# Delta-rule attention ahead of two dense mixers: the old state's keys in three narrow products and one subtraction

## The edit

`old_keys` multiplied the keys' high part with the state's high part and rest at once (96 columns, high result in columns 0 to 47, rest result in columns 48 to 95), then the keys' rest with the state's high part (48 columns). It now makes three products of 48 columns, all added up in the first 48 columns. DVE then subtracts once, in place in PSUM, where it subtracted twice, by way of `rf`. The right side of a carried unit lies in `pairs(0)` instead of `pairs(1)`.

```diff
     def right_side(u):
-        return pairs(1) if carries(u) else rf[:]
+        return pairs(0) if carries(u) else rf[:]
...
         def r_firsts(u):
             dve.wait_ge(v_in[u % 2], 16 * (u // 2 + 1))
-            need(dve, r_high, u)
-            need(dve, r_rest, u)
             dve.wait_ge(p_prod, n_carried(u + 1))
-            stt(out=rf[:], in0=pairs(0), scalar=-1.0 / UP ** 2, in1=vf[u % 2][:], op0=ALU.mult, op1=ALU.add).then_inc(r_first, 1)
-
-        def r_seconds(u):
-            dve.wait_ge(r_first, n_carried(u + 1))
-            stt(out=pairs(1), in0=pairs(1), scalar=-1.0 / UP ** 2, in1=rf[:], op0=ALU.mult, op1=ALU.add).then_inc(r_second, 1)
+            stt(out=pairs(0), in0=pairs(0), scalar=-1.0 / UP ** 2, in1=vf[u % 2][:], op0=ALU.mult, op1=ALU.add).then_inc(r_first, 1)
...
             if carries(u):
-                dve.wait_ge(r_second, n_carried(u + 1))
-                r = pairs(1)
+                dve.wait_ge(r_first, n_carried(u + 1))
+                r = pairs(0)
...
             if live(n) and carries(n):
                 r_firsts(n)
-                r_seconds(n)
...
                 for n in range(HP):
-                    for i, r in enumerate(SIDES):
-                        mm(slot(b, r, n, True), kq[u % KQ][d, 0, n, 0, r:r + C],
-                           s[d, i * HP + n].rearrange("p x e -> p (x e)"), start=n == 0, stop=False, skip_group_check=True)
-                    for i, r in enumerate(SIDES):
-                        last = mm(slot(b, r, n, False), kq[u % KQ][d, 1, n, 0, r:r + C], s[d, i * HP + n, 0],
-                                  start=False, stop=True, skip_group_check=True)
+                    for a, x in ((0, 1), (1, 0), (0, 0)):
+                        for i, r in enumerate(SIDES):
+                            last = mm(slot(b, r, n, False), kq[u % KQ][d, a, n, 0, r:r + C], s[d, i * HP + n, x],
+                                      start=n == 0 and a == 0 and x == 1, stop=a == x == 0, skip_group_check=True)
```

More of the change, by code:

```diff
@@ L224, in attention @@
     zl_prod, zl_ready = m.sem("zl_prod"), m.sem("zl_ready")
-    p_prod, r_first, r_second = (m.sem(n) for n in ("p_prod", "r_first", "r_second"))
+    p_prod, r_first = m.sem("p_prod"), m.sem("r_first")
     r_ready, r_high, r_rest = (m.sem(n) for n in ("r_ready", "r_high", "r_rest"))
```

## The program it belongs to

```python
for t in range(S):
    kt, vt, bt = (k_n[:, :, t], v[:, :, t], beta[:, :, t, None])
    y[:, :, t] = np.einsum('bhd,bhde->bhe', q[:, :, t], state)
    v_old = np.einsum('bhde,bhd->bhe', state, kt)
    state = state + bt[:, :, :, None] * np.einsum('bhd,bhe->bhde', kt, vt - v_old)
x = y.transpose(0, 2, 1, 3).reshape(B, S, H * D)
x = _moe_ref(x, ...)       # x @ w_in, norm, w_spatial, gate, w_out
x = _moe2_ref(x, ...)      # theta = x @ w_theta, cos/sin, token mix, w_ch
```

## Baseline

| what | value |
|---|---|
| device time, median of 3 (lowest to highest) | 878.86 us (877.66 to 879.31) |
| the profiled execution | 878.7 us, span 876.8 us |
| PE busy, matmuls | 807.4 us (92%), 13224 |
| DVE busy | 554.9 us (63%) |
| ACT busy | 434.0 us (49%) |
| POOL busy | 343.0 us (39%) |
| chain that ended last | PE 79%, DVE 8%, issue 7%, ACT 3% |

### One profiled run, no edit

One profiled execution on the slowest core, in us unless ns is written; L12 is line 12 of the kernel. 1 busy time (PEld: TensorE's weight loads), 2 busy tenths in 40 slices (PEclk: granted clock), 3 DMA queues, 4 the chain that ended last, 5 costly groups with the idle time before them and its releaser, 6 DMA issues.

```text
span 876.8 us, 30682 instructions
## 1 busy us (share of the span) xinstructions
PE 807.4 (92%) x13224; PEld 750.9 (86%) x13224; DVE 554.9 (63%) x1088; ACT 434.0 (49%) x833; POOL 343.0 (39%) x388
## 2 busy tenths in 40 slices
PE   0778999889989888899999999999999999999998
PEld 0567877777878777679999999999999999999997
DVE  3679888888878788649436346256456745636434
ACT  4747777777767766455234233243445323334221
POOL 4767888988878786233000000000022111121220
PEclk9989999999999999999999999999999999999999
DMA  7742222222222210310000000001500100100101
GB/s 251 231 135 69 69 70 80 59 80 64 71 68 68 79 41 13 120 56 1 1 1 1 1 0 0 0 1 64 207 1 1 55 1 1 55 0 0 55 1 54
DMA packets 26667, 46.56 MB, mean 53 GB/s; under 512 B 2736, under 2 KB 16560, under 8 KB 26544
## 3 DMA queue, kind: packets, MB, share of 16 engines
q1 hardware_dynamic: 26544, 44.74, 15.5%
HBM read 37.85 MB, written 4.72 MB: 49 GB/s over the span
## 4 chain that ended last, share of the span: by engine, by line
PE 79%; DVE 8%; issue 7%; ACT 3%; POOL 2%; DMA 2%; SPq 0%; DVEq 0%; POOLq 0%; ACTq 0%
PE dense_ps L1157 17%; PE dense_ps L1158 16%; PE dense_ps L1159 16%; PE t_ps L932 4%; PE front_ps L897 4%; PE t_ps L919 3%; PE z_ps L941 3%; PE side_ps L1001 2%; PE side_ps L1043 2%; PE t_ps L928 1%; PE extra_ps L1055 1%; PE front_ps L884 1%; DMA qT_in<-in_q 1%; DVE t L743 1%; PE extra_ps L966 1%
## 5 line engine op out<-in xcount | busy, mean ns | idle before, releaser
L1359 POOL TENSOR_TENSOR vn_f<-vn_f 128x384 f32<-128x384 f32 x24 | 24.5, 1022 | 393.6 <-ACT vn_f L1404 393.6
L1157 PE MATMUL dense_ps<-w_spatial_pair,vn_pair 128*128 128x384 f32 x336 | 112.2, 334 | 0.0
L1158 PE MATMUL dense_ps<-w_spatial_pair,vn_pair 128*128 128x384 f32 x336 | 112.2, 334 | 0.0
L1159 PE MATMUL dense_ps<-w_spatial_pair,vn_pair 128*128 128x384 f32 x336 | 112.2, 334 | 0.0
L734 DVE TENSOR_TENSOR w_more<-t_ps,ident_band_lower 64x256 f16<-64x256 f32 x192 | 80.1, 417 | 13.5 <-PE t_ps L919 11.1
L521 ACT ACTIVATE t<-t_ps 128x512 f16<-128x512 f16 (+1 forms) x144 | 60.1, 417 | 37.2 <-PE t_ps L932 30.8
L1600 DVE TENSOR_TENSOR vn_pair<-vn_f,vn_pair 128x384 fp32r<-128x384 f32 x48 | 31.7, 661 | 58.7 <-ACT vn_pair L1366 58.7
L1159 PEld LDWEIGHTS dense_ps<-w_spatial_pair,vn_pair 128*128 128x128 f32 x336 | 63.1, 188 | 0.0
L1158 PEld LDWEIGHTS dense_ps<-w_spatial_pair,vn_pair 128*128 128x128 f32 x336 | 63.1, 188 | 0.0
L1157 PEld LDWEIGHTS dense_ps<-w_spatial_pair,vn_pair 128*128 128x128 f32 x336 | 63.1, 188 | 0.0
L1536 DVE BATCH_NORM_STATS2 stats<-v_u_f 128x6 f32<-128x512 f32 x24 | 16.7, 694 | 63.2 <-ACT v_u_f L1424 63.1
(11 more groups left out here) (231 smaller groups left out, 2519.6 us busy)
## 6 DMA issues: line engine op xcount, KB each, us to landing
qT_in<-in_q SPq DMA_DIRECT2D x24, 256.0 KB, 2.9
mask_beta<-in_beta_rows SPq DMA_DIRECT2D x48, 128.0 KB, 2.9
k_in<-in_k SPq DMA_DIRECT2D x24, 192.0 KB, 2.5
v_in<-in_v SPq DMA_DIRECT2D x24, 192.0 KB, 2.9
outT<-g_f SPq DMA_DIRECT2D x6, 576.0 KB, 3.1
w_spatial_f<-in_w_spT SPq DMA_DIRECT2D x3, 768.0 KB, 6.6
w_in_f<-in_k SPq DMA_DIRECT2D x3, 576.0 KB, 8.0
x_f<-in_k SPq DMA_DIRECT2D x3, 576.0 KB, 9.9
```

Source lines behind the costliest of these rows:

```text
L1157: mm(out, lhs(LO), rhs(HI), start=first, stop=False)
L1158: mm(out, lhs(HI), rhs(LO), start=False, stop=False)
L1159: return mm(out, lhs(HI), rhs(HI), start=False, stop=last)
L1359: tt(ta[:, r], ta[:, r], xt[:, r], ALU.mult).then_inc(zr_full, 1)
```

## On the chip

Run time went up by 1.2%.

The changed kernel took 889.27 us (median of 8 runs, 886.53 to 892.2) against 879.15 us for the kernel before (10 runs): ratio 1.0117, 95% interval 1.0095 to 1.0139, so 10 us more, 8.4 to 12.2. The profiled execution took 886.25 us, its span is 884.4 us. The forecast was 880.9 us, 876.3 to 884.5.

What follows compares the result with a forecast made beforehand. The prediction took PE to set the pace in attention (busy 36.95 of 40 us), with DVE close behind. It summed 6.8 + 0.5 - 4.5 - 1 to about +2 us, so 880.9 us, range 876.3 to 884.5 us.

Steps and rivals of the forecast that it cites:

- price of 7.3 us on PE: Attention, PE: 6.8 us for sixteen more `old_keys` matmuls a unit in 22 units, plus 0.5 us of issue gaps.
- gain of 5.5 us on DVE: Attention, PE's waits on DVE: 4.5 us where the subtraction's chain ends, plus 1 us from other short waits ending sooner.
- The subtraction gives 4 to 5 us, and a freer DVE 1 us.: Carried units: PE's wait behind the subtraction's chain shrinks 0.2 us a unit, 4 to 5 us; other waits about 1 us.
- Sixteen more products at 19 ns are 0.31 us a unit, 6.8 us.: `old_keys`, 32 to 48 matmuls: each added one costs 19 ns on PE, 0.31 us a unit, 6.8 us in 22 units.
- The number counts: `old_keys` on PE: halving the columns buys nothing; the number of matmuls sets the time, 19 ns each.
- 700 more instructions add about 0.5 us of issue gaps.: Attention, PE: some 700 more instructions may add about 0.5 us of "issue" gaps, idle time that no engine ends.

## Review

### Why the prediction was wrong

The change traded one DVE subtraction (0.57 us) in each of 22 units for sixteen more narrow matmuls with their weight loads on PE. The direction was right, the size was not: +10 us where +2 us was forecast. The forecast was a price of 7.3 us on PE less a gain of 5.5 us on DVE. With the sixteen products alone, both subtractions kept, the kernel took 10.2 us more (5.2 to 15.3). With the one subtraction alone and the matmuls as before it took 0.1 us less (2.7 less to 2.6 more). So the step that failed is the gain: of the 8 us by which the forecast was short, 5.5 are a gain that never came, and the interval excludes it. The other 3 us are on the price, whose forecast still lies within its interval, though its reason was wrong.

**The main cause.** What the change paid for was, for the larger part, the number of PE instructions. PE's instructions arrive in transfers of 16384 bytes, one for each 126 or so matmuls with their loads. In attention the products are so short that PE uses such a block up in about 4.1 us (79 transfers in 322 us), and behind 45 of 79 transfers in the kernel before, 56 of 80 in the changed one, it stands still until 1.4 us after the landing. The change adds 704 instructions, 2.75 blocks; the instruction queue made 102 transfers instead of 99. With 768 instructions taken away at the same array time (in the products of the outputs, each made twice as wide and half as many) the kernel became 6.7 us faster (4.2 to 9.3); by that rate 704 are worth 6.1 us (3.9 to 8.5) of the 10. With narrow products widened in four places, so that the array had at least 0.19 us more a unit, the change's own amount, and no instruction more, the time stayed (1.0000, 0.9972 to 1.0027). The two together show that it is instructions more than columns.

**The subtraction gives 4 to 5 us, and a freer DVE 1 us.** This is the step that failed: it gave nothing. PE's wait on the Newton add (the DVE operation that ends the chain of the subtraction) did fall, from 3.5 to 0.8 us, but with this part of the change alone the kernel took 0.9999 of the time before (0.9969 to 1.0030). The likely reason is that a wait on another engine and a wait for instructions do not add up: while PE waits on DVE, its next block lands, and with the first wait gone PE arrives sooner at the second. The trace of that kernel fits, with 27.4 us of waits on "issue" where there were 20.5, but a kernel with an unchanged attention stage has 28.1 us, so the reason is argued and not shown. The prediction counted as gain every wait that the profile puts down to DVE, and took it from the weight loads (1.4 us in 84 us); the matmuls themselves waited 0.8 us there in the same stretch.

**Sixteen more products at 19 ns are 0.31 us a unit, 6.8 us.** The size came near, partly by luck. The 19 ns were taken from `outputs` and the solve (0.59 us and 0.62 us for 32); `old_keys` itself took 0.47 us for 32 in the same trace, 15 ns each, and 0.66 us for 48 after, 14 ns each. So the array had 0.19 us a unit more, 4.2 us. "The number counts" was right, but the number that counts is that of instructions that PE has to be given, 17 ns for a matmul with its load by the run with 768 fewer.

**700 more instructions add about 0.5 us of issue gaps.** The rows showed the gaps (1.4 us at one line); the prediction called them gaps that no engine ends and scaled them as a small share of the span, without asking what ends them. At 6.1 us for 704 instructions this term was far too small for what it names; the two terms together, 7.3 us, stand against 10.2 us measured. The gaps' common distance of 126 matmuls, and the landings in front of them, stand in the trace of before too.

The Trainium skill, "Runtime: NRT & Kernel Launch", section Instruction fetch mechanics, says that the fetch is hidden because the sequencer issues more slowly than the memory is filled. Here the measurement disagrees: PE stopped for 0.73, 0.82, 0.98 and 1.09 us at four boundaries in a row.

**What stays open.** About 4 us of the 10 are not accounted for by the instruction rate, though the intervals nearly close the gap. Two candidates: the array time, of which some may get through, and the granted clock. Its mean over the span was 0.983 to 0.990 in the changed kernel's executions, and 0.994 in the profiled one of before. In the changed kernel's trace it fell from 2.4 to 1.2 GHz for 10 us at 366 us, just after PE had stood for 1.9 us. The kernel before had one fall of 3.4 us in the same stretch, after PE had stood for 2.2 us, so the length of the gap alone does not set that of the fall. The kernel with the sixteen products alone had the long fall as well (10 us at 365 us). Taking the mean of 0.987 and, for the kernel before, 0.991 (from the executions beside the experiments), that is 7 us more at half clock, at most 3.5 us of time. With the 6.1 us this estimate would close the sum, but what causes the falls was not tested. Nor does one run separate instructions from array time everywhere: 350 such products put into the dense part, where transfers are 22 us apart, cost 11 us as well (6.7 to 14.6). By the trace of that kernel 8.8 us of it are array time and changes of form, in a stage where PE had no idle time to take them out of.

### What to carry to other kernels

When a stage is made of very short matmuls, count PE instructions as well as array time: here a matmul with its load cost about 17 ns (6.7 us for 384) even where its columns were free. In this kernel one wide product for two narrow ones was worth keeping for that reason alone, though another engine then had an operation more. And if PE stops at lines that have nothing in common, at a fixed distance in instructions, work taken off other engines may not shorten the stage, as here: look for that distance before giving a wait its price.

### What the runs showed of the hardware

- Transfers of 16384 bytes on the instruction queue take about 1.0 us each in attention; from the start of one to PE's going on after a gap it is 2.46 us (median), 1.4 us of it after the landing.
- The next such transfer starts 1.5 us (median) after PE has gone on from a stop, before and after the change alike, and in no trace here do two start less than 3.29 us apart in attention. So in the mean a block of 256 instructions that holds less than about 3.9 us of work (1.5 and 2.46, an estimate from these two medians) would end in a stop, and array time added behind the start of the transfer would be taken out of the stop.
- One-column matmuls of 64x1 weights between 64x64 ones took 120 ns each, where 64x64 products by 48 or 96 columns start every 14 to 19 ns.
- Thirty-three semaphore increments on PE a unit cost 112 us, about 150 ns each; the mean granted clock of that kernel fell to 0.91, so part of the 112 us may be the clock's.
- Doubling the columns of half of the products, from 48 to 96, lengthened a group of 32 by only 0.06 us (`old_keys`, 0.47 to 0.53 us).
- Two float32 products of 128x128 by 128, each of them two matmuls in the trace, cost 1.07 us among 64x64 float16 ones.
